# The place of the probability transpositions in a step of attention that runs beside dense tiles

### What does this kernel compute?

```python
def _attn_ref(q, k, v):                       # (4, 8, 576, 64)
    scores = scale * np.matmul(q, k.transpose(0, 1, 3, 2))
    scores = np.where(masks[None], scores, -1000000000.0)
    scores = scores - np.max(scores, axis=-1, keepdims=True)
    attn = np.exp(scores)
    attn = attn / (np.sum(attn, axis=-1, keepdims=True) + 1e-09)
    return np.matmul(attn, v)

def _moe_ref(x, w_in, w_out):                 # (2304, 512) x (512, 2048), (2048, 512)
    h = x @ w_in
    g = h * (1.0 / (1.0 + np.exp(-1.702 * h)))
    return g @ w_out

def _moe2_ref(x, w_skip, w_gate, w1, w2):     # 8 experts, hidden size 1024
    ...
    e_idx = np.argmax(xc @ w_gate, axis=1)
    for e in range(E):
        h = np.maximum(xc[e_idx == e] @ w1[e], 0.0)
        y[e_idx == e] = gate_w * (h @ w2[e])
    out[do_compute] = xc + y
```

### What does the change do?

In steps that run beside dense tiles (step 15 and later) TensorE issues `transpose_probs(step - LT)` ahead of `scores` and `context` of that step. In the steps that run alone the order stays as it was. No other engine's program differs.

```diff
             def attention(step):
+                transposes = LT <= step < NSEQ + LT
+                if transposes and step >= STEPS_ALONE:
+                    transpose_probs(step - LT)
                 if step < NSEQ and step % 2 == 0:
                     scores(step // 2)
                 if context_of(step) is not None:
                     context(context_of(step))
-                if LT <= step < NSEQ + LT:
+                if transposes and step < STEPS_ALONE:
                     transpose_probs(step - LT)
```

### What did one profiled run look like?

One profiled execution on the slowest core, in us unless ns is written; L12 is line 12 of the kernel. 1 busy time (PEld: TensorE's weight loads), 2 busy tenths in 40 slices (PEclk: granted clock), 3 DMA queues, 4 the chain that ended last, 5 costly groups with the idle time before them and its releaser, 6 DMA issues.

```text
span 683.6 us, 13912 instructions
## 1 busy us (share of the span) xinstructions
PE 649.9 (95%) x4887; PEld 541.3 (79%) x4888; DVE 365.4 (53%) x1329; ACT 349.1 (51%) x1009; POOL 163.3 (24%) x210
## 2 busy tenths in 40 slices
PE   8989999999999999999999999999999689997984
PEld 4568888888888888989989899899887467776662
DVE  2867774565455524334334343343567558887741
ACT  3878875665655533333333333334445357776640
POOL 3446521232223202001001010010031454456330
PEclk9999999999999999999999999999999889999997
DMA  6558734333421253200201102001243187887730
GB/s 211 163 166 254 247 113 160 107 88 102 167 78 41 81 180 115 93 1 2 93 1 31 61 0 91 2 0 63 78 111 123 33 277 259 269 279 244 264 114 14
DMA packets 45414, 81.62 MB, mean 119 GB/s; under 512 B 6848, under 2 KB 10944, under 8 KB 45344
## 3 DMA queue, kind: packets, MB, share of 16 engines
q1 hardware_dynamic: 41360, 75.01, 33.7%
q0 software_dynamic: 3440, 4.67, 2.6%
q10 hardware_dynamic: 544, 1.05, 0.4%
HBM read 64.54 MB, written 16.94 MB: 119 GB/s over the span
## 4 chain that ended last, share of the span: by engine, by line
PE 84%; issue 4%; DVE 4%; DMA 2%; POOL 2%; ACT 2%; SPq 0%; DVEq 0%; POOLq 0%
PE ph L1478 28%; PE px L1491 28%; PE pe_h L1576 6%; PE py L1596 5%; PE pscore L1428 3%; PE ptrans L1437 3%; PE pctx L1450 2%; PE rest_out L1618 2%; PE rest_out L1638 2%; PE px L1688 2%; DMA more_raw<-we 1%; POOL probs L718 1%; PE ph L1502 1%; DVE w_lo L1069 1%; PE phT L1585 1%
## 5 line engine op out<-in xcount | busy, mean ns | idle before, releaser
L1478 PE MATMUL ph<-x_hi,w_hi 128*128 128x256 f32 x576 | 166.0, 288 | 0.4 <-DVE x_lo L1130 0.4
L1478 PE MATMUL ph<-x_lo,w_hi 128*128 128x256 f32 x576 | 160.4, 278 | 0.0
L1478 PE MATMUL ph<-x_hi,w_lo 128*128 128x256 f32 x576 | 160.2, 278 | 0.0
L1227 DVE SCALAR_TENSOR_TENSOR gated<-gated,ph 128x256 f32<-128x256 f32 x144 | 60.6, 421 | 185.6 <-ACT gated L953 185.6
L1491 PE MATMUL px<-w_hi,g_hi 128*128 128x512 f32 x288 | 117.7, 409 | 0.0
L1478 PEld LDWEIGHTS ph<-x_hi,w_hi 128*128 128x128 f32 x576 | 108.2, 188 | 7.6 <-issue 3.3
L1491 PE MATMUL px<-w_hi,g_lo 128*128 128x512 f32 x288 | 113.6, 394 | 0.0
L1491 PE MATMUL px<-w_lo,g_hi 128*128 128x512 f32 x288 | 113.0, 392 | 0.0
L1478 PEld LDWEIGHTS ph<-x_lo,w_hi 128*128 128x128 f32 x576 | 108.7, 189 | 3.7
L1478 PEld LDWEIGHTS ph<-x_hi,w_lo 128*128 128x128 f32 x576 | 108.6, 188 | 0.0
L953 ACT ACTIVATE gated<-ph 128x256 f32<-128x256 f32 x144 | 54.9, 382 | 99.9 <-PE ph L1478 99.9
(11 more groups left out here) (232 smaller groups left out, 970.4 us busy)
## 6 DMA issues: line engine op xcount, KB each, us to landing
more_raw<-we SPq DMA_DIRECT2D x96, 256.0 KB, 6.3
w_raw<-wf SPq DMA_DIRECT2D x32, 256.0 KB, 4.2
w_raw<-we SPq DMA_DIRECT2D x32, 256.0 KB, 3.7
vs<-vw SPq DMA_DIRECT2D x16, 384.0 KB, 3.3
qs<-qT SPq DMA_DIRECT2D x16, 288.0 KB, 3.8
ks<-kT SPq DMA_DIRECT2D x16, 288.0 KB, 4.8
xT_dram<-x_stage SPq DMA_DIRECT2D x16, 288.0 KB, 3.1
x_lo<-xT_dram SPq DMA_DIRECT2D x8, 512.0 KB, 3.9
```

Source lines behind the costliest of these rows:

```text
L1227: nc.vector.scalar_tensor_tensor(gated[s % 2][:, :], gated[s % 2][:, :], 1.0, ph[s % 2][:, 0:TT], ALU.add, ALU.mult).then_inc(gated_done, 1)
L1478: last = nc.tensor.matmul(ph[f % 2][:, 0:TT], up_w(w, k, f), x[p][:, k, :], start=(at == 0 and n == 0), stop=(at == KD - 1 and n == 2))
```

### What were the times without the change?

| | |
|---|---|
| time, median of 3 runs | 681.32 us (680.95 to 682.27) |
| the profiled execution's own time | 685.23 us |
| its span | 683.6 us |
| TensorE (PE) busy | 649.9 us, 95% |
| VectorE (DVE) busy | 365.4 us, 53% |
| ScalarE (ACT) busy | 349.1 us, 51% |
| GpSimd (POOL) busy | 163.3 us, 24% |
| TensorE's share of the chain that ended last | 84% |

### What was expected?

Beside the dense tiles the prediction took TensorE's own stream as the bound. Waits for the normalisation, 1.2 us with half given back, made about +0.6 us: 681.9 us, range 680.2 to 683.6 us.

### Faster or slower?

Change in run time: +0.89%.

The changed kernel took 686.26 us (median of 7 runs, 684.45 to 689.27) against 680.54 us (7 runs, 679.09 to 682.27): ratio 1.0089, 95% interval 1.0063 to 1.0116. It is slower by 0.9%, about 5.7 us (4.3 to 7.9 by the interval), outside the predicted range.

What follows compares the result with a forecast made beforehand.

Steps and rivals of the forecast that it cites:

- a wait of TensorE for GpSimd's normalisation: Even steps 16 to 64 beside dense tiles: transpositions moved ahead may wait for the normalisation; about +0.6 us in all.
- one size for 25 steps: Even steps 16 to 64: a mean wait of 0.05 us in each, 1.2 us, half given back for the weights' load.
- The slack of 1.6 us: In one even step the transpositions were due 1.6 us after the normalisation's end; moved ahead, they wait some 0.1 us.
- the number of changes between full and half-size tiles: On TensorE's array: as many changes as before, so nothing expected from them.
- less draining at the change from `up`: TensorE, up to scores, short transpositions between: 0.08 us in each of 25 steps could give 679.3 us; chance of faster 0.22.
- ScalarE's earlier input: ScalarE's copy: input a little earlier, but its 6.1 us wait is off the path and the copy then awaits the context.

### Why was the prediction wrong?

The prediction named the right mechanism, a wait of TensorE for GpSimd's normalisation, but sized it at about +0.6 us where the kernel lost 5.7 us, and so missed the outcome. It forecast 681.9 us with 680.2 to 683.6 us; the changed kernel took 686.26 us against 680.54 us.

**The main cause.** With the transpositions ahead of scores and context, TensorE waits for GpSimd's normalisation in the five even steps 16 to 24 beside dense tile 0, and falls 5.85 us behind the kernel before in them; the whole stretch beside dense tiles loses 6.53 us. There the normalisation takes 2.05 us instead of 0.92, because VectorE splits the dense weights into high and low parts at the same time (two subtractions of 128 x 512, 1.28 us). With those subtractions held until the normalisation is done, in the new order, it took 0.85 us, the loss of 5.85 us in these steps was 0.00, and the kernel took 680.60 us. With the new order beside tile 0 alone the kernel took 688.65 us, and beside tiles 1 to 3 alone 679.87 us; the kernel before took 680.77 us beside all three. Two extra subtractions a step planted beside tile 1 cost 7.0 us from step 31 on in the new order and 1.6 us in the old.

**The Trainium skill on it.** The page "SBUF — State Buffer", section "Who interferes with whom", states that a VectorE instruction with two SBUF inputs contends with a GpSimd instruction that reads SBUF, and that the port pair they share is an exclusive lock. On that the trace agrees: the normalisation took 0.92 us alone, 2.05 us beside 1.28 us of subtractions of two SBUF inputs. The same section says that the order of issue, not the shape, decides who blocks; here the normalisation of 96 x 384 is recorded as starting 0.08 to 0.15 us ahead of the subtractions and is held up all the same, and the one of 108 x 324 starts 0.15 us ahead and is not. So the trace does not bear that out, as far as the recorded starts of GpSimd's instructions can be trusted.

**The step that failed: one size for 25 steps.** The prediction took the normalisation's end from three even steps of tiles 1 and 2, found slacks of -0.1, -0.1 and +0.2 us for the moved transpositions, made 0.05 us of wait in the mean of them, and multiplied by 25: 1.2 us, of which it gave half back. Eight of the 25 steps lie beside tile 0, before 105 us; none of the three was taken from there, and the stretch in which it read TensorE's waits begins at 98 us. Five of those eight lost 5.85 us, 1.2 us each in the mean, for the normalisation that it took to last 0.92 us lasts 2.05 us there. Of the four tiles beside attention only that one has weights to convert. The slack of 1.6 us that the transpositions had, and that the prediction saw vanish, is what hid 1.1 us more of normalisation in the kernel before.

**The same term elsewhere.** Where the normalisation takes 0.92 us the estimate was of the right size: with the new order beside tiles 1 to 3 alone the kernel fell 0.89 us behind over 17 even steps, 0.05 us each. It comes almost only from items of 96 x 384. A step beside tile 1 of the kernel after shows it: the normalisation ends at 119.89, the last matmul of `up` starts at 119.74, and the transpositions' weights follow at 119.95, 0.21 us behind it. In the odd step after it, where the normalisation ended in time, they follow the last matmul of `up` by 0.02 us (124.74 and 124.76).

```profile
118.97 0.92 POOL L718 TENSOR_TENSOR probs<-probs,row_inv 96x384 f32<-96x384 f32 x1 [4.21 <-DVE row_inv L1097]
...
119.74 0.28 PE L1481 MATMUL ph<-x_hi,w_lo 128*128 128x256 f32 x1
119.95 0.28 PEld L1437 LDWEIGHTS ptrans<-ident,probs 96*128 96x128 f32 x3
```

**No catching up.** The prediction's waits were small enough not to ask whether they repeat. They do: the normalisation hangs on VectorE's work of the odd step before, which hangs on the end of `up` in that step, so that it comes the same time after TensorE in each pair of steps: in step 21 the normalisation starts 1.49 us behind VectorE's first instruction for `up`'s result in both kernels. A pair of steps from 16 to 26 took 8.84 to 9.07 us where the kernel before took 7.36 to 8.34 us, until the shapes of the items changed.

**What held.** That the number of changes between full and half-size tiles of TensorE's array is the same and costs nothing: where no normalisation was tight (steps 45 to 48) both kernels kept the same pace to 0.01 us. The gain that the prediction held possible, less draining at the change from `up`, is there and is given back at once: in step 46 the first transposition starts 0.11 us behind the last matmul of `up`, where the scores had started 0.21 us behind it, but what follows the transpositions starts 0.38 us behind them instead of 0.26. The number is not free where it changes: with the transpositions between scores and context, one change more, each even step from 26 on cost 0.1 us more, and that kernel took 686.24 us. That ScalarE's earlier input brings nothing: its waits for TensorE in that place were 5.9 us against 6.1 us.

**What stays open.** Why GpSimd is held up with some items and VectorE with others: normalising 108 partitions for 96, or 126 or 108 columns of each 128, left 1.95 to 2.12 us in tile 0, and items that start alike, 0.15 us ahead of the subtractions, go either way. One instruction a block made it 2.34 us; the kernel then took 697.27 us in the new order and 684.08 us in the old. And why the times of a kernel spread over several us, in the new order (683.98 to 693.39 us with the first even step beside the dense tiles in the old order) as in the kernel before (677.20 to 687.22 us in one set); part of it is in the stage of the experts, which took 165.4 to 171.6 us in the profiled executions of the kernels that do all the work.

### What carries over to other kernels?

Before work is moved ahead in an in-order queue, its input's lateness has to be read in every stage in which the move acts, above all in a stage where other work runs beside it: a slack that is small in one stage can be negative in the next. What stands ahead of a waiting instruction is what hides the wait; move the instruction in front of it, and everything behind it, here the scores and then VectorE's masks, is late too. If a GpSimd instruction is on such a path, look at what VectorE runs at the same moment, and compare the durations of one shape over the stages.

### What did the runs show of the hardware?

- GpSimd's multiplication of 96 x 384 took 0.92 us, and 2.05 to 2.12 us when VectorE's two subtractions (1.28 us, both inputs in SBUF) followed 0.08 to 0.15 us behind its recorded start. With a semaphore between the two subtractions it took 1.52 us. Multiplications of 108 x 324 with the same subtractions 0.15 us behind their start kept 0.82 us, and the subtractions took 1.82 us.
- Behind the wait of 1.5 to 2.5 us at the first even step TensorE's granted clock fell in some profiled executions, 0.57 from 47 to 51 us in one, and the matmuls of `up` came every 0.21 us instead of 0.11, the level of 1.2 GHz instead of 2.4. That step took 6.86 us in one execution with a fall and 5.31 us in one without, with the same wait of 2.47 us ahead of it in both. A wait of 2.2 us in a later step was followed by a fall (granted 0.68 from 164 to 168 us) in one kernel, and one of 2.3 us by none (1.00) in another.
